# One chip, one core: y of a gated scan made transposed, two heads side by side, and turned back

## The chip, the core and the metric

The kernel runs on one core of a Trainium2 chip. The metric is the device time of one execution in microseconds (us). The kernel before took 645.53 us, the median of three runs (645.49 to 646.45).

TensorE multiplies: it holds a stationary operand (at most 128 rows by 128 columns), streams the columns of a moving operand past it, and writes to PSUM, a memory of 8 banks of 128 partitions. VectorE and ScalarE read PSUM and the on-chip memory, GpSimd and SyncE here mostly issue DMAs. The engines run by themselves and meet at semaphores.

## What is computed

Three stages, one after the other:

```
# 1. gated scan, for 2 batches x 8 heads, 768 steps, head size D = 48 (a is normalised first)
S_re, S_im = ar*S_re - ai*S_im + outer(k_t, v_t),  ar*S_im + ai*S_re
y_t = q_t @ S_re                                  # 48 numbers for each head and step
# 2. mixture of 8 experts over the 1536 rows x = (y of 8 heads side by side, 384 wide)
logits = x @ w_gate;  expert = argmax;  gate = softmax of the chosen one
out = gate * (relu(x @ w1[expert]) @ w2[expert])   # at most `capacity` rows an expert
# 3. RMS norm and a gated layer: (silu(xn @ w_gate) * (xn @ w_val)) @ w_out
```

## The kernel before, in words

The program is written engine by engine; each engine runs its own list in order, and the order of the work is what is written there. Before the scan the steps are cut into NC = 8 chunks of C = 96 steps. Products of the a's inside a chunk are folded into q and k, so that within a chunk y is a masked attention and between chunks a state of 96 x 56 a head (complex: R = 96 rows; 48 columns of v and 8 more, DW = 56) is carried. The 8 extra columns are v times the head's slice of the router's weights: y's columns 48 to 55 summed over the 8 heads are the logits.

The names: `QT` and `KTt` hold q and k transposed (96 rows, 96 steps a chunk and head), `VV` v with the 8 extra columns (96 steps x 56), `KS` a chunk's k by steps (loaded from DRAM, two buffers), `PR` the masked scores (96 x 96 a head, two buffers), `ST` the state (96 x 56 a head, two buffers), `SX`, `SA`, `SJ`, `SXR` its parts.

For chunk c TensorE's list is: the sums KS^T VV of 16 heads (L1425, banks 3 and 4, one bank a batch; waits for the state of the chunk before); the scores of chunk c+1 in four groups of four heads (L1391, banks 1, 2, 7 in turn; each group waits until VectorE has masked the one three before); the swap of the state's halves (L1437, two products a batch); then y of chunk c (L1452 to L1455): for each head PR^T VV and, from chunk 1 on, QT^T ST added to it. The output is 96 steps x 56 columns, from partition 0 on, 8 heads side by side in bank 5 (batch 0) or 6 (batch 1). In chunk 7 there are no sums, scores or swap. All of these are fp32 products; each leaves two records in the trace, while a turn (`pe.transpose`) leaves one.

VectorE's list for a chunk: the state before decay (L994), the mask of the first group of scores (L966), the logits of chunk c-1 (`scores_of`, L976: a sum over heads of columns 48 to 55 of banks 5 and 6), a split for the swap (L1004), a product (L1006), the masks of the other groups, the new state (L1013, L1018). ScalarE's: SX copied (L657, one a batch), y copied out (L663: columns 0 to 47 of each head to `XS`). SyncE's: the chunk's rows from XS to DRAM (L373), the next KS (L357), and ahead of the loop the first expert's W1 (L338) and W2 (L343; into `S2`, words 29184 to 32255 of each partition).

After the scan VectorE computes the routing from the logits (L1099 on), GpSimd gathers the rows of the first experts, and TensorE, VectorE and ScalarE run 8 experts (L1519, L1563) and the gated layer (L1519, L1605).

Ahead of the scan TensorE turns v and scores it (`turn`, L1346 and L1334) and then q and k (L1324, 128 rows and 96 stationary columns, 128 streamed, banks 0 to 5).

Of the kernel before, what the change touches and what calls it, by code (L numbers as in the profile page):

```python
# [5 lines left out]
def gated_scan_moe_glu_kernel(  # L6
# [41 lines left out]
    P = 128  # L48
# [58 lines left out]
    with ctx:  # L107
# [70 lines left out]
        SJ = region(9728, BH, DW, parts=R)  # L178
        XS = region(10624, 2, DM, parts=C)
        logit = region(13184, NX, E, parts=C)  # L180

        EG = P // BH
        EW = D // EG
# [48 lines left out]
        def routed(*shape, dt=fp32, parts=C):  # L232
# [37 lines left out]
            a_scaled prefix_prod prefix_done q_scaled k_scaled inv_squares q_turned q_evac k_turned k_evac k_evac_late  # L270
            ends_ready ends_turned ends_evac min_ready min_turned safe_ready
            kh_stored kh_stored_last ks_turned ks_evac sc_done sc_masked sums_done statex_ready sx_high sx_split swapped states_ready
            y_done y_evac tile_scored
            general_in general_sqrt general_sq general_out general_stored general_prep
            general_step general_tile general_turned general_evac general_scored
            logit_ready expo_ready onehot_ready counts_done marks_ready is_pos_ready is_pos_used
# [38 lines left out]
        def _(sp):  # L315
# [46 lines left out]
            fetch_ks(1)  # L362
            for half in range(2):
                fetch_w1(0, half)
            for half in range(2):
                fetch_w2(0, half)

            for c in range(NC):
                if 2 <= c + 1 < NC - 1:
                    fetch_ks(c + 1)  # L370
                for b in range(B):
                    sp.wait_ge(s["y_evac"], B * c + b + 1)
                    sp.dma_start(x_c[b, c], XS[:, b, :]).then_inc(x_store[b], 16)  # L373


            sp.wait_ge(s["onehot_ready"], 1)
# [161 lines left out]
        def _(act):  # L538
# [109 lines left out]
            def sx_half(b, half):  # L648
                return SXR[0:R, half, b * H * DW:(b + 1) * H * DW]

            for c in range(NC):
                if c < NC - 1:
                    for b in range(B):
                        act.wait_ge(s["statex_ready"], B * c + b + 1)
                        if c >= 1:
                            act.wait_ge(s["swapped"], B * (c - 1) + b + 1)
                        act.activation(sx_half(b, 0), SX[:, b * H:(b + 1) * H].rearrange("r n d -> r (n d)"),  # L657
                                       ACT.Copy).then_inc(s["sx_high"], 1)
                for b in range(B):
                    act.wait_ge(s["y_done"], B * c + b + 1)  # L660
                    if c >= 1:
                        act.wait_ge(x_store[b], 16 * c)
                    act.activation(XS[:, b, :].rearrange("p (n d) -> p n d", n=H),  # L663
                                   bank[5 + b][0:C, 0:H * DW].rearrange("p (n d) -> p n d", n=H)[:, :, 0:D],
                                   ACT.Copy).then_inc(s["y_evac"], 1)


            for b in range(B):
# [148 lines left out]
        def _(dve):  # L817
# [150 lines left out]
                                      causal[:].unsqueeze(1).broadcast_to([C, TG, C]), ALU.mult)\  # L968
                       .then_inc(s["sc_masked"], 1)

            def scores_of(c):

                for b in range(B):
                    dve.wait_ge(s["y_evac"], B * c + b + 1)
                    parts = bank[5 + b][0:C, 0:H * DW].rearrange("p (n d) -> p d n", n=H)[:, D:DW, :]
                    dve.tensor_reduce(logit[:, b * NC + c, :], parts, AX, ALU.add).then_inc(s["tile_scored"], 1)  # L976

            dve.wait_ge(s["ends_evac"], 2)
# [4 lines left out]
            for c in range(NC):  # L983
                if c < NC - 1:
                    if c == 0:
                        dve.wait_ge(s["kh_stored_last"], 16)
                    for b in range(B):
                        hb = slice(b * H, (b + 1) * H)
                        dve.wait_ge(s["sums_done"], B * c + b + 1)
                        summed = bank[3 + b][0:R, 0:H * DW].rearrange("r (n d) -> r n d", n=H)  # L990
                        if c == 0:
                            dve.tensor_copy(SX[:, hb], summed).then_inc(s["statex_ready"], 1)
                        else:
                            dve.tensor_tensor(SX[:, hb], summed, ST[:, c % 2, hb], ALU.add)\  # L994
                               .then_inc(s["statex_ready"], 1)
                    dve.wait_ge(s["statex_ready"], B * (c + 1))
                    if c + 1 < NC:
                        masks(c + 1, [0])
                    if c >= 1:
                        scores_of(c - 1)  # L1000
                    for b in range(B):
                        dve.wait_ge(s["sx_high"], B * c + b + 1)
                        bs = slice(b * H * DW, (b + 1) * H * DW)
                        dve.tensor_tensor(SXR[0:R, 1, bs], SX.rearrange("r n d -> r (n d)")[:, bs],  # L1004
                                          SXR[0:R, 0, bs].bitcast(fp32), ALU.subtract).then_inc(s["sx_split"], 1)
                    link(dve.tensor_tensor(SA, SX, A1c[:, :, c:c + 1].broadcast_to([R, BH, DW]), ALU.mult))  # L1006
                if 1 <= c < NC - 1:
                    masks(c + 1, range(1, HG))
                if c < NC - 1:
                    for b in range(B):  # L1010
                        hb = slice(b * H, (b + 1) * H)
                        dve.wait_ge(s["swapped"], B * c + b + 1)
                        link(dve.tensor_tensor(SJ[:, hb],  # L1013
                                               bank[3 + b][0:R, 0:H * DW].rearrange("r (n d) -> r n d", n=H),
                                               A2c[:, hb, c:c + 1].broadcast_to([R, H, DW]), ALU.mult))
                        if c >= 1:
                            dve.wait_ge(s["y_done"], B * c)
                        dve.tensor_tensor(ST[:, (c + 1) % 2, hb], SA[:, hb], SJ[:, hb], ALU.add)\  # L1018
                           .then_inc(s["states_ready"], 1)
                    dve.wait_ge(s["states_ready"], B * (c + 1))  # L1020
# [295 lines left out]
        def _(pe):  # L1316
# [24 lines left out]
            for g in range(NV // TG):  # L1341
# [7 lines left out]
                if g >= 1:  # L1349
                    v_scores(g - 1)  # L1350
            v_scores(NV // TG - 1)

            for g in range(NG):
                if g == 0:
# [47 lines left out]
            def score(t, scored):  # L1402
# [4 lines left out]
                                     start=(m == 0), stop=(m == KM - 1))  # L1407
                last.then_inc(scored, 1)

            pe.wait_ge(s["k_evac"], NG - LATE)  # L1410
            pe.wait_ge(s["k_evac_late"], LATE)
            for g in range(HG):
                group(0, g)
            for c in range(NC):
                if c < NC - 1:
# [4 lines left out]
                    for b in range(B):  # L1420
                        if c >= 1:
                            pe.wait_ge(s["states_ready"], B * (c - 1) + b + 1)
                        for h in range(H):
                            n = b * H + h
                            last = pe.matmul(bank[3 + b][0:R, h * DW:(h + 1) * DW], KS[:, c % 2, n, :],  # L1425
                                             VVc[:, n, c, :], start=True, stop=True)
                        last.then_inc(s["sums_done"], 1)
                if c + 1 < NC:
                    for g in range(HG):
                        group(c + 1, g)  # L1430
                if c < NC - 1:
                    for b in range(B):
                        pe.wait_ge(s["sx_split"], B * c + b + 1)
# [10 lines left out]
                for b in range(B):  # L1444
                    if c == 0 and b == 1:
                        pe.wait_ge(s["ends_evac"], 2)
                    if c >= 1:
                        pe.wait_ge(s["tile_scored"], B * (c - 1) + b + 1)
                    for h in range(H):
                        n = b * H + h  # L1450
                        y = bank[5 + b][0:C, h * DW:(h + 1) * DW]
                        last = pe.matmul(y, PR[:, c % 2, n, :], VVc[:, n, c, :], start=True, stop=(c == 0))  # L1452
                        if c >= 1:
                            last = pe.matmul(y, QTc[:, n, c, :], ST[:, c % 2, n, :], start=False, stop=True)  # L1454
                    last.then_inc(s["y_done"], 1)  # L1455


            pe.wait_ge(s["safe_ready"], 1)
# [176 lines left out]
```

## Time and profile before

| what | value |
|---|---|
| median of 3 runs | 645.53 us |
| profiled execution | 646.34 us |
| its span, first to last instruction | 644.6 us |
| mean granted TensorE clock | 0.955 |
| TensorE (PE) busy | 525.1 us, 81% |
| VectorE (DVE) busy | 404.1 us, 63% |
| ScalarE (ACT) busy | 265.7 us, 41% |
| GpSimd (POOL) busy | 61.2 us, 9% |
| DMA | 67.92 MB, mean 105 GB/s |

The profile is of one execution. PE are TensorE's products, PEld its loads of stationary operands, which run beside them. L1452 is line 1452 of the kernel. A line such as "L1452 PE MATMUL bank<-arena 96*96 96x56 f32 x256" reads: line, engine, operation, what it writes and reads (almost everything on chip lies in one tensor, `arena`), the stationary operand (rows*columns), the moving operand, and how many. A product's end is modelled and overlaps the next ones, so what a product costs in a row of them is the step from one start to the next, not its duration. Idle time of an engine that isn't the bottleneck costs nothing.

### The profile page before, as it was taken

What the parts mean: (1) busy time and instruction counts of PE and PEld (TensorE: products, weight loads), DVE (VectorE), ACT (ScalarE), POOL (GpSimd) and SP (SyncE); (2) the same over time, 40 slices, a digit from 0 to 9 for tenths busy, and PEclk for the clock granted to TensorE, in tenths of its full rate; (3) what the DMA queues carried; (4) which work ended last, traced back from release to release, by engine and by line L of the source; (5) the groups of instructions that cost most, each with busy time, mean ns of one, the idle gap of its engine ahead of it and who ended that gap; (6) DMA issues with size and microseconds to landing.
All of it is one profiled execution on the core that took longest, in us unless ns stands there. A gap on an engine that the chain in (4) does not pass through costs nothing.

```text
span 644.6 us, 9682 instructions
## 1 busy us (share of the span) xinstructions
PE 525.1 (81%) x3765; PEld 516.8 (80%) x3765; DVE 404.1 (63%) x696; ACT 265.7 (41%) x511; POOL 61.2 (9%) x82
## 2 busy tenths in 40 slices
PE   0039405049999995499999999999999999999998
PEld 0039404047999995399999999999999999999997
DVE  4999999997775774489978887565213413331321
ACT  4932127278211113167766667465014303511320
POOL 2000000000000000411571002121100010001000
PEclk9999997669999997599999999999999999999999
DMA  8990000114822311648889864521000000000001
GB/s 325 327 180 1 1 0 1 73 73 175 260 57 75 92 29 31 210 133 274 256 218 315 263 249 154 177 70 28 22 25 1 1 37 1 2 13 24 1 1 37
DMA packets 55740, 67.92 MB, mean 105 GB/s; under 512 B 27424, under 2 KB 45216, under 8 KB 55184
## 3 DMA queue, kind: packets, MB, share of 16 engines
q1 hardware_dynamic: 49712, 56.87, 29.0%
q0 software_dynamic: 2880, 7.30, 3.5%
q10 hardware_dynamic: 3104, 3.16, 1.4%
q8 instruction: 28, 0.46, 0.3%
q14 instruction: 16, 0.13, 0.1%
HBM read 53.14 MB, written 14.17 MB: 104 GB/s over the span
## 4 chain that ended last, share of the span: by engine, by line
PE 73%; DVE 4%; ACT 3%; DMA 1%; issue 1%; DVEq 0%; POOL 0%; POOLq 0%; ACTq 0%
PE bank L1519 34%; PE bank L1605 12%; PE bank L1563 10%; PE bank L1391 3%; PE bank L1452 3%; PE bank L1425 3%; PE bank L1454 3%; PE bank L1324 1%; ACT arena L610 1%; DMA arena<-x_scratch,src_i 1%; PE bank L1437 1%; PE bank L1528 1%; DVE arena L913 1%; PE bank L1538 1%; PE bank L1479 0%
## 5 line engine op out<-in xcount | busy, mean ns | idle before, releaser
L1300 DVE TENSOR_TENSOR HF<-arena,bank 128x384 f32<-128x384 f32 x48 | 26.6, 554 | 91.1 <-PE bank L1519 86.7
L1519 PE MATMUL bank<-XNT,WG 128*128 128x384 f32 x432 | 82.9, 335 | 0.0
L1519 PE MATMUL bank<-XNT,WV 128*128 128x384 f32 x432 | 82.6, 334 | 0.0
L798 ACT ACTIVATE arena<-bank 128x384 f32<-128x384 f32 x48 | 23.6, 492 | 134.7 <-PE bank L1519 134.6
L1519 PEld LDWEIGHTS bank<-XNT,WV 128*128 128x128 f32 x432 | 75.6, 188 | 0.0
L1605 PE MATMUL bank<-WO,HT 128*128 128x384 f32 x432 | 75.5, 334 | 0.0
L1519 PEld LDWEIGHTS bank<-XNT,WG 128*128 128x128 f32 x432 | 75.4, 188 | 0.0
L1605 PEld LDWEIGHTS bank<-WO,HT 128*128 128x128 f32 x432 | 74.9, 188 | 0.0
L1324 PE MATMUL bank<-ident,arena 128*96 128x128 f32 x192 | 28.2, 317 | 56.7 <-DVE arena L902 56.2
L1519 PE MATMUL bank<-XDT,W 128*128 128x256 f32 x576 | 72.9, 289 | 1.6 <-DVE XDT L1174 1.3
L1519 PEld LDWEIGHTS bank<-XDT,W 128*128 128x128 f32 x576 | 72.2, 197 | 2.2 <-issue 2.2
L1324 PEld LDWEIGHTS bank<-ident,arena 128*96 128x96 f32 x192 | 24.9, 148 | 59.8 <-DVE arena L902 32.4
L1563 PE MATMUL bank<-W,HT 128*128 128x384 f32 x384 | 68.8, 336 | 0.0
L1563 PEld LDWEIGHTS bank<-W,HT 128*128 128x128 f32 x384 | 66.3, 188 | 0.0
L1346 PE MATMUL bank<-ident,arena 96*104 96x96 f32 x64 | 13.5, 370 | 42.3 <-DMA arena<-in_moe_w_gate_dram 42.3
L1285 DVE COPY arena<-bank 128x384 f32<-128x384 f32 x12 | 6.7, 558 | 63.4 <-PE bank L1605 63.4
L1346 PEld LDWEIGHTS bank<-ident,arena 96*104 96x104 f32 x64 | 11.1, 227 | 42.2 <-issue 42.2
L756 ACT ACTIVATE W<-S 128x384 fp32r<-128x384 f32 x64 | 33.3, 520 | 28.0 <-DVE arena L1230 28.0
L1211 DVE TENSOR_TENSOR W<-S,W 128x384 fp32r<-128x384 f32 x64 | 35.5, 555 | 8.3 <-ACT W L756 8.3
L1452 PE MATMUL bank<-arena 96*96 96x56 f32 x256 | 39.9, 247 | 0.0
L1454 PE MATMUL bank<-arena 96*96 96x56 f32 x224 | 37.3, 248 | 0.0
L1452 PEld LDWEIGHTS bank<-arena 96*96 96x96 f32 x256 | 31.3, 165 | 0.6
(185 smaller groups left out, 847.5 us busy)
## 6 DMA issues: line engine op xcount, KB each, us to landing
S<-in_moe_w_dram SPq DMA_DIRECT2D x32, 768.0 KB, 5.7
kh_scratch<-arena SPq DMA_DIRECT2D x4, 1152.0 KB, 4.1
arena<-kh_scratch SPq DMA_DIRECT2D x6, 576.0 KB, 4.8
y_scratch<-arena ACTq DMA_DIRECT2D x16, 192.0 KB, 5.7
arena<-in_a_re_dram SPq DMA_DIRECT2D x4, 576.0 KB, 7.4
arena<-in_a_im_dram SPq DMA_DIRECT2D x4, 576.0 KB, 8.5
arena<-in_q_dram SPq DMA_DIRECT2D x4, 576.0 KB, 13.6
arena<-in_k_dram SPq DMA_DIRECT2D x4, 576.0 KB, 16.9
```

The source lines that it names most:

```text
L756: act.activation(W2[:, 0, f, :], S2[:, f, :], ACT.Copy).then_inc(s["w2_high"], 1)
L798: act.activation(SG[:, f % 2, :], bank[2 + f % 2][:, 0:TB], ACT.Silu)\
L1211: dve.tensor_tensor(W2[:, 1, f, :], S2[:, f, :], W2[:, 0, f, :].bitcast(fp32), ALU.subtract).then_inc(s["w2_ready"], 1)
L1300: dve.tensor_tensor(HF[:, f % 2, :], SG[:, f % 2, :], bank[4 + f % 2][:, 0:TB], ALU.mult)\
L1324: last = pe.transpose(bank[slot % 6][0:R, j * P:(j + 1) * P], src_b[:, g * TG + j].rearrange("p r d -> p (r d)"), ident[:])
L1346: last = pe.transpose(bank[g % 2][0:D + DW, j * C:(j + 1) * C], flat_v[:, at:at + D + DW], ident[0:C, 0:C])
L1391: last = pe.matmul(bank[SC_BANK[m % 3]][0:C, j * C:(j + 1) * C], KTc[:, g * TG + j, c, :], QTc[:, g * TG + j, c, :], start=True, stop=True)
L1452: last = pe.matmul(y, PR[:, c % 2, n, :], VVc[:, n, c, :], start=True, stop=(c == 0))
L1454: last = pe.matmul(y, QTc[:, n, c, :], ST[:, c % 2, n, :], start=False, stop=True)
L1519: last = pe.matmul(to, l, r, start=(n == 0), stop=(n == len(steps) - 1))
L1563: done = pe.matmul(bank[4 + j][:, 0:DM], HT[:, a, f, j * P:(j + 1) * P], W2[:, b, f, :], start=(f == 0 and k == 0), stop=(f == FT - 1 and ...
L1605: last = pe.matmul(bank[6 + n % 2][:, 0:DM], HT2[:, a, f, t * P:(t + 1) * P], WO[:, b, f, :], start=(f == 0 and k == 0), stop=(f == FT2 - ...
```

## The change

y is computed with the operands exchanged: the stationary operand is VV (or ST), 56 columns, and PR (or QT) is streamed, 96 columns. The output is y transposed, 56 columns of y by 96 steps. Two heads share a block of 96 PSUM columns: one writes partitions 0 to 55, the other 64 to 119. Four such blocks make a batch of 8 heads (bank 5 or 6). ScalarE copies the whole 128 x 384 block to a new buffer `YT` (two of 384 words, at word 29184, where `S2` lies). TensorE turns each of the four blocks back (`rows`) into bank 0: 96 steps x 128, heads 64 columns apart. From there ScalarE copies columns 0 to 47 of each head to XS (`rows_out`), and after it VectorE sums columns 48 to 55 (`scores_of`); both batches use bank 0, one after the other.

The order: the turns of batch 0 of chunk c-1 stand behind the sums of chunk c, those of batch 1 behind the scores of chunk c+1; those of the last chunk at the end. VectorE's `scores_of` is split likewise: batch 0 where it was, batch 1 behind the masks. ScalarE copies the rows of c-1 between SX and y of chunk c. Ahead of q's turns, two products by zeros clear banks 5 and 6 (partitions 56 to 63 and 120 to 127 are never written by y).

SyncE's loop runs one round later for the rows: in round c it issues the keys of chunk c+1 and then the rows of chunk c-1. W2 of expert 0 is loaded behind the loop, once the last turns are done.

```
+        YT = region(29184, B, H // 2, C)
...
@@ sync
-            for half in range(2):
-                fetch_w2(0, half)
-
-            for c in range(NC):
-                if 2 <= c + 1 < NC - 1:
-                    fetch_ks(c + 1)
-                for b in range(B):
-                    sp.wait_ge(s["y_evac"], B * c + b + 1)
-                    sp.dma_start(x_c[b, c], XS[:, b, :]).then_inc(x_store[b], 16)
+            for c in range(NC + 1):
+                if 2 <= c + 1 < NC - 1:
+                    fetch_ks(c + 1)
+                if c >= 1:
+                    for b in range(B):
+                        sp.wait_ge(s["x_evac"], B * (c - 1) + b + 1)
+                        sp.dma_start(x_c[b, c - 1], XS[:, b, :]).then_inc(x_store[b], 16)
+            sp.wait_ge(s["y_turned"], B * NC)
+            for half in range(2):
+                fetch_w2(0, half)
...
@@ scalar
+            def rows_out(c, b):
+                act.wait_ge(s["y_turned"], B * c + b + 1)
+                if c >= 1:
+                    act.wait_ge(x_store[b], 16 * c)
+                act.activation(XS[:, b, :].rearrange("p (n d) -> p n d", n=H),
+                               bank[0][0:C, :].rearrange("p (n d) -> p n d", n=H)[:, :, 0:D],
+                               ACT.Copy).then_inc(s["x_evac"], 1)
...
+                if c >= 1:
+                    for b in range(B):
+                        rows_out(c - 1, b)
                 for b in range(B):
                     act.wait_ge(s["y_done"], B * c + b + 1)
                     if c >= 1:
-                        act.wait_ge(x_store[b], 16 * c)
-                    act.activation(XS[:, b, :].rearrange("p (n d) -> p n d", n=H),
-                                   bank[5 + b][0:C, 0:H * DW].rearrange("p (n d) -> p n d", n=H)[:, :, 0:D],
-                                   ACT.Copy).then_inc(s["y_evac"], 1)
+                        act.wait_ge(s["y_turned"], B * (c - 1) + b + 1)
+                    act.activation(YT[:, b].rearrange("p m t -> p (m t)"), bank[5 + b][:, 0:H // 2 * C], ACT.Copy)\
+                       .then_inc(s["y_evac"], 1)
+            for b in range(B):
+                rows_out(NC - 1, b)
...
@@ vector
-            def scores_of(c):
+            def scores_of(c, batches=range(B)):
-                for b in range(B):
-                    dve.wait_ge(s["y_evac"], B * c + b + 1)
-                    parts = bank[5 + b][0:C, 0:H * DW].rearrange("p (n d) -> p d n", n=H)[:, D:DW, :]
+                for b in batches:
+                    dve.wait_ge(s["x_evac"], B * c + b + 1)
+                    parts = bank[0][0:C, :].rearrange("p (n d) -> p d n", n=H)[:, D:DW, :]
                     dve.tensor_reduce(logit[:, b * NC + c, :], parts, AX, ALU.add).then_inc(s["tile_scored"], 1)
...
                     if c >= 1:
-                        scores_of(c - 1)
+                        scores_of(c - 1, [0])
...
                 if 1 <= c < NC - 1:
                     masks(c + 1, range(1, HG))
+                    scores_of(c - 1, [1])
...
@@ tensor
             v_scores(NV // TG - 1)
+            for b in range(B):
+                pe.matmul(bank[5 + b][:, 0:H // 2 * C], ident[:], zeros[:, 0:H // 2 * C], start=True, stop=True)\
+                  .then_inc(s["y_cleaned"], 1)
...
+            def rows(c, b):
+                pe.wait_ge(s["y_evac"], B * c + b + 1)
+                if B * c + b >= 1:
+                    pe.wait_ge(s["x_evac"], B * c + b)
+                    pe.wait_ge(s["tile_scored"], B * c + b)
+                for m in range(H // 2):
+                    last = pe.transpose(bank[0][0:C, m * P:(m + 1) * P], YT[:, b, m, :], ident[:])
+                last.then_inc(s["y_turned"], 1)
...
+                if c >= 1:
+                    rows(c - 1, 0)
                 if c + 1 < NC:
                     for g in range(HG):
                         group(c + 1, g)
+                if c >= 1:
+                    rows(c - 1, 1)
...
                     if c >= 1:
-                        pe.wait_ge(s["tile_scored"], B * (c - 1) + b + 1)
-                    for h in range(H):
-                        n = b * H + h
-                        y = bank[5 + b][0:C, h * DW:(h + 1) * DW]
-                        last = pe.matmul(y, PR[:, c % 2, n, :], VVc[:, n, c, :], start=True, stop=(c == 0))
+                        pe.wait_ge(s["y_evac"], B * (c - 1) + b + 1)
+                    for m in range(H // 2):
+                        ys = [bank[5 + b][k * P // 2:k * P // 2 + DW, m * C:(m + 1) * C] for k in range(2)]
+                        ns = [b * H + 2 * m + k for k in range(2)]
+                        for y, n in zip(ys, ns):
+                            last = pe.matmul(y, VVc[:, n, c, :], PR[:, c % 2, n, :], start=True, stop=(c == 0))
                         if c >= 1:
-                            last = pe.matmul(y, QTc[:, n, c, :], ST[:, c % 2, n, :], start=False, stop=True)
+                            for y, n in zip(ys, ns):
+                                last = pe.matmul(y, ST[:, c % 2, n, :], QTc[:, n, c, :], start=False, stop=True)
                     last.then_inc(s["y_done"], 1)
+            for b in range(B):
+                rows(NC - 1, b)
```

## Rows read from the trace of the kernel before

**Rows 1.** The page: busy time, share of the span and instructions of each engine.

```profile
PE 525.1 (81%) x3765; PEld 516.8 (80%) x3765; DVE 404.1 (63%) x696; ACT 265.7 (41%) x511; POOL 61.2 (9%) x82
```

**Rows 2.** Busy us (count) of each engine by stretch, then clock, DMA share, GB/s.

```profile
183.70:195.40 11.70, 11.70 (x135) 11.53 (x134) 7.91 (x15) 2.13 (x4) 0.00 (x0) 1.00 0.31 78
...
247.80:268.20 20.40, 5.32 (x40) 3.34 (x40) 12.94 (x48) 6.07 (x13) 5.50 (x5) 0.56 0.37 111
268.20:644.60 376.40, 372.05 (x2334) 370.87 (x2334) 189.19 (x405) 159.11 (x356) 50.20 (x48) 0.99 0.32 102
```

**Rows 3.** TensorE in order of time: start us, length us, line, operands, count.

```profile
169.31 2.85 PE L1452 MATMUL bank<-arena 96*96 96x56 f32 x32
171.99 2.88 PE L1425 MATMUL bank<-arena 96*96 96x56 f32 x32
...
183.69 2.88 PE L1425 MATMUL bank<-arena 96*96 96x56 f32 x32
186.41 2.92 PE L1391 MATMUL bank<-arena 96*96 96x96 f32 x32
189.10 1.03 PE L1437 MATMUL bank<-SXR,swap_r 96*96 96x448 f32 x4
189.98 0.29 PE L1452 MATMUL bank<-arena 96*96 96x56 f32 x2
190.11 0.33 PE L1454 MATMUL bank<-arena 96*96 96x56 f32 x2
...
195.38 2.88 PE L1425 MATMUL bank<-arena 96*96 96x56 f32 x32
```

**Rows 4.** The same, at the turns of q.

```profile
145.00 0.38 PE L1361 MATMUL bank<-ident,a_end 128*96 128x128 f32 x2
145.21 0.27 PE L1364 MATMUL bank<-ident,end_min 128*1 128x128 f32 x1
145.32 2.78 PE L1324 MATMUL bank<-ident,arena 128*96 128x128 f32 x24
```

**Rows 5.** Groups in the scan: count | busy us, mean ns | idle before.

```profile
L1452 PE MATMUL bank<-arena 96*96 96x56 f32 x256 | 39.9, 247 | 0.0
L1454 PE MATMUL bank<-arena 96*96 96x56 f32 x224 | 37.3, 248 | 0.0
...
L1425 PEld LDWEIGHTS bank<-arena 96*96 96x96 f32 x224 | 19.6, 165 | 0.1
```

**Rows 6.** ScalarE in order of time, one chunk.

```profile
187.26 0.58 ACT L657 ACTIVATE SXR<-arena 96x448 fp32r<-96x448 f32 x1 [0.36 <-DVE arena L994]
192.86 0.49 ACT L663 ACTIVATE arena<-bank 96x384 f32<-96x384 f32 x1 [5.02 <-PE bank L1454]
```

**Rows 7.** The chain of waits in order of time: start us, us, what.

```profile
247.59 0.18 PE bank L1454 x2
...
248.31 0.22 DVE arena L976
```

**Rows 8.** VectorE in order of time, the same chunk.

```profile
187.85 0.34 DVE L976 TENSOR_REDUCE arena<-bank 96x8 f32<-96x64 f32 x2
...
191.70 0.61 DVE L1013 TENSOR_TENSOR arena<-bank,A 96x448 f32<-96x448 f32 x1
...
193.53 0.62 DVE L1018 TENSOR_TENSOR arena<-arena 96x448 f32<-96x448 f32 x1
```

**Rows 9.** The weights' landing buffer: count, duration ns, first and last start.

```profile
L756 ACT ACTIVATE W<-S x8: 514/517/518, 268.4 to 279.6; 128x384 fp32r<-128x384 f32 x8
...
L343 SPq DMA_DIRECT2D S<-in_moe_w_dram x4: 367/482/686, 160.0 to 280.7; - x4
...
DMA to landing us min/median/max: 4.2/4.7/11.5
```

**Rows 10.** TensorE between the turns of v and of q.

```profile
96.59 4.58 PE L1324 MATMUL bank<-ident,arena 128*96 128x128 f32 x24 [24.30 <-DVE arena L902]
```

**Rows 11.** As rows 2, from the scan's end on.

```profile
269.20:274.30 5.10, 5.08 (x24) 5.09 (x25) 1.74 (x5) 1.59 (x4) 0.56 (x1) 0.50 0.49 183
```

More of the change, by code:

```diff
@@ L272, in gated_scan_moe_glu_kernel @@
             kh_stored kh_stored_last ks_turned ks_evac sc_done sc_masked sums_done statex_ready sx_high sx_split swapped states_ready
-            y_done y_evac tile_scored
+            y_cleaned y_done y_evac y_turned x_evac tile_scored
             general_in general_sqrt general_sq general_out general_stored general_prep
```

## The prediction

> **What bounds the kernel now.** I began with the page's busy times, went on to the table by stretch, and then read the scan instruction by instruction. TensorE is busy for 525.1 of 644.6 us [rows 1]. The change lies in one stretch, the eight chunks of the scan from 158 to 248 us. In a middle chunk (183.7 to 195.4) TensorE is busy for the whole 11.70 us at full clock, while VectorE has 7.91 us of work and ScalarE 2.13 [rows 2]. So a chunk lasts as long as its products. Between the scan and the first expert lie 20.4 us that VectorE, GpSimd and a gather set (TensorE busy 5.3); from 268.2 on TensorE is busy for 372 of 376 us [rows 2]. What the scan loses or wins therefore goes through to the end, unless the clock or a late load changes it.
>
> A chunk on TensorE [rows 3]: 32 records of the sums (L1425, 2.72 us to the next line), 32 of the scores (L1391, 2.69), 4 of the swap (L1437, 0.88) and 64 of y (L1452, L1454) from 189.98 to 195.38, 5.40 us. Each fp32 product leaves two records. A y record thus costs 84.4 ns, and so does a sums record (2.72/32 = 85). What sets these 85 ns? Sums and y stream 56 columns, the scores 96, and all step alike; what they share is a stationary operand of 96 columns. The first two y records after the swap, whose weights had time to be loaded ahead, take 0.29 us for a pair where later pairs take 0.33 [rows 3]: with a record of 0.248 us that is a step of 0.04 to 0.05 against 0.08. So 56 streamed columns need about 48 ns and the load of 96 stationary ones needs 85. Streaming has its own price: the turns, 128 columns in one record, start 24 times in 2.78 us with 0.27 for the last one, (2.78 - 0.27)/23 = 109 ns [rows 4], 0.85 ns a column. By that, 96 columns stream in 82 ns.
>
> **The change part by part.**
> *The y products.* Operands swap sides: the stationary operand has 56 columns and 96 are streamed. The number of products stays, 256 + 224 = 480 records [rows 5]. A load takes 56/96 of 85, 50 ns; streaming takes 82. In one stream nothing is won. Only if the two heads, whose outputs lie at partitions 0 and 64, stream at the same time is a record cheaper: two records in 82, so 41 ns each, if loads overlap too; 50 if the loads follow one another. The order helps: both records of head A, then both of head B, so A's second can run beside B's first. The nearest row, the loads' step, never shows two loads at once, so I take 50; ends 41 and 85. Before: 7 x 5.40 + 2.68 (chunk 0, 169.31 to 171.99 [rows 3]) = 40.5 us. After: 480 x 0.050 = 24.0. Removed: 16.5 us.
>
> *The turning back.* 8 chunks x 2 batches x 4 turns = 64, each the shape of L1324's (128 rows, 96 stationary columns, 128 streamed) at 109 ns: 7.0 us added, all on TensorE's path. In chunks 1 to 6 they should start without waiting: the first four stand behind the sums, 2.7 us after y ended, and ScalarE's copy needs 0.49 [rows 6]; the other four stand behind the scores, another 2.7 us on, while the copy out and the row of logits they wait for need 0.49 + 0.22.
>
> *The last chunk and the tail.* In chunk 7 there are no sums or scores to hide behind. After y of chunk 6 ends (call it 0), the first turns issue until 0.44; ScalarE is on the second batch's copy until 0.69, copies the turned rows until 1.19, VectorE reduces until 1.44, and only then, at 1.5, may the second turns use bank 0: a wait of 1.06 us. At the end, y's last record is followed by its copy (to 0.69), the first rows out (to 1.21), their reduce (to 1.46), the second turns (from about 1.6 to 2.2), their copy (2.73) and reduce (2.98). Before, this tail is 0.94 us, from 247.59, where the step of y's last record ends, to the reduce's end at 248.53 [rows 7]. Of the 2.04 more, 0.88 are turns already counted; 1.16 are waits. Added: 2.2 us. Behind these waits VectorE's routing queues, and everything after it.
>
> *VectorE and ScalarE.* VectorE's first reduce of a chunk now waits for ScalarE's copy out of bank 0, which stands behind the second copy of SX (187.26 to 187.84 [rows 6]) and so ends at about 188.33; today the reduce starts at 187.85 [rows 8]. Behind it on VectorE queue the split (L1004) and, on TensorE, the swap. The split of the first batch would end at 189.2, while the swap moves from 189.10 to 189.98 by the turns ahead of it: 0.8 us to spare. The second reduce moves behind the masks. y's wait for the logits becomes one for ScalarE's copy of y, which ends a scores' length before.
>
> Today the new state of both batches is ready at 194.15, 5.05 us after the swap starts at 189.10, and that of the first at about 192.9 [rows 3, 8]. With the second turns (0.44) ahead of the swap VectorE gets that much lead and gives back one reduce, some 0.15: 3.5 and 4.75 us. TensorE reaches the next sums 0.88 + 3.2 = 4.1 us after the swap's start and their second half at 5.4, so nothing waits. At 41 ns a record it is 3.5 and 4.9: about 0.1 us of wait a chunk. ScalarE gains 16 copies of 0.49 us, in a chunk where it is idle for 9.5 of 11.7 [rows 2].
>
> *SyncE.* The load of expert 0's W2 (2 issues, 0.48 us each in the middle [rows 9]) moves from 160 us to behind the last row stores, which would be at about 241. W2 is first read at 268.4, so about 261 after the change; the longest landing of these weights is 11.5 us, so it is there by 254 and costs nothing, and it lies ahead of the gather. If it did come late, ScalarE would stand before L756 with the expert's products behind it. The next keys are issued before the preceding row stores instead of after them: earlier than now, when no sums wait for them. Zero.
>
> *Clearing banks 5 and 6.* Two products of 384 columns, 4 records x 0.33 us = 1.3 us (2.6 at half clock), fall where TensorE waits 24.3 us for VectorE's L902 [rows 10]. Zero.
>
> *The clock.* In the gap behind the scan it falls (0.56 on average [rows 2]), and the first 5.1 us of the expert's products, 24 of them, run at half, 1.2 GHz [rows 11]. All of it shifts with the scan; where the rise falls against the products can move by up to that half, so I allow 1.5 us either way and take zero.
>
> **Sum:** -16.5 + 7.0 + 2.2 = -7.3 us. The profiled execution took 646.34 (span 644.6), so 639.0; it lies 0.8 above the median of the three runs, and from 645.53 the same step gives 638.2.
>
> A rule of the Trainium skill that speaks against the change: "TensorEngine Tiling (Array Packing)", Key Properties, says that a change of tiling mode drains the array. Here no row shows such a change for certain. The nearest is L1364, a turn with one stationary column between turns with 96: it starts 0.11 us after the one before and the next starts 0.11 after it, the ordinary step [rows 4].
> What a drain would cost follows from rows alone: a record lasts 0.248 us and its successor starts after 0.085, so emptying the array costs 0.16; 8 stretches of y, entered and left, 16 x 0.16 = 2.6 us.
>
> **Rivals.**
> (a) *The halves stream one after the other* (the other side). Place: the y stretch of each chunk; price: a record stays at 82 to 85 ns, so nothing is removed and 7.0 + 2.2 = 9.2 are added: 654.7. It decides from a step of (40.5 - 9.2)/480 = 65 ns upward. For it: every pair of records of the scan starts at least one load or one stream apart. Against it: no product before writes anything but partitions from 0 on, so the trace has had no occasion to show it.
> (b) *Loads of the halves overlap as well*: 41 ns, 480 x 0.041 = 19.7, removed 20.8, less 6 x 0.1 of VectorE: -11.0, so 634.5. For it: the loads of the next product already lie under the running one. Against it: 85 ns loads in a row.
> (c) *Each change of width drains the array*: -7.3 + 2.6 = -4.7, 640.8.
> (d) *In halves a load isn't hidden under a product*: 82 + 50 = 132 ns a record, 480 x 0.132 = 63.4, so +22.9 + 9.2 = +32: 677.6. Against it: loads of 165 ns start every 85 under products of 248, in the sums for one [rows 3, 5].
> The Trainium skill, "TensorE: Matmul & The Clock Gate", Part 3, says that a weight load overlaps a running matmul only if its row group differs. All of these products use the same 96 rows, and by [rows 3, 5] they overlap; in this trace the rule doesn't hold for the whole array, and for halves no run here shows it.
> (e) *It does little*: the halves overlap in part, at some 65 ns, and the sum is near nothing: 645.5.
>
> **From cases to numbers.** Forecast 0.40, (a) 0.24, (b) 0.20, (c) 0.08, (d) 0.05, (e) 0.03. 0.2% (1.3 us) is about what a measurement of this kernel can tell from no change. Faster: 0.40 + 0.20 + 0.08 = 0.68; same 0.03; slower 0.24 + 0.05 = 0.29. The likeliest case's own range is 635 to 642. The range reaches from (b) with the clock's 1.5 us, 633, to (a), 655; it leaves out (d) and the far ends.
>
> **What would show it.** Right: the y stretch of a middle chunk takes about 3.2 us with steps that alternate between near zero and about 82 to 100 ns; eight turns of 109 ns a chunk without a gap; a chunk of about 10.4 us; the last reduce about 3 us after y's last record. Wrong: y steps of 82 to 85 ns throughout (a), of 130 (d), a hole of 0.16 us ahead of and behind each y stretch (c), sums that wait for VectorE's L1018, or an L756 that waits for a DMA.

## The result, and the profile after

The changed kernel takes 638.1 us, the median of four runs (636.7 to 638.53), beside 645.58 us for the kernel before in the same series (645.49 to 646.45): ratio 0.9874, 95% interval [0.986, 0.9887]. Forecast were 638.2 and a range of 633 to 655. The profiled execution is the fastest of the four, 636.7 us with a span of 635.0, so the two profiles lie 9.6 us apart where the medians lie 7.5 apart. Which part of that belongs to the change is the main question below.

The first views are the page's busy row of TensorE, then the table by stretch (a middle chunk from sums to sums, the routing, the rest; columns as in [rows 2], engines in the page's order).

```profile
PE 516.4 (81%) x3833; PEld 503.1 (79%) x3833; DVE 403.9 (64%) x696; ACT 273.3 (43%) x527; POOL 62.8 (10%) x82
```

```profile
180.68:190.73 10.05, 10.05 (x143) 9.51 (x141) 7.91 (x16) 3.00 (x6) 0.00 (x0) 1.00 0.37 88
238.80:260.00 21.20, 5.32 (x40) 3.35 (x40) 13.43 (x50) 6.29 (x13) 5.94 (x6) 0.53 0.68 207
260.00:634.95 374.95, 371.61 (x2334) 370.44 (x2334) 188.39 (x404) 158.71 (x354) 51.40 (x48) 0.99 0.32 101
```

Against [rows 1, 2]: TensorE has 68 records more and 8.7 us less work. A middle chunk takes 10.05 us instead of 11.70, still without a gap on TensorE and at full clock, and VectorE has the same 7.91 us of work in it. Behind the scan the table is nearly the old one, except for DMA (0.68 against 0.37: W2 now lands there).

The same chunk on TensorE in order of time answers to [rows 3]; L1455 are the sums, L1437 the turns, L1411 the scores, L1471 the swap, L1487 and L1490 the two products of y.

```profile
180.68 2.92 PE L1455 MATMUL bank<-arena 96*96 96x56 f32 x32
183.44 0.60 PE L1437 MATMUL bank<-ident,arena 128*96 128x128 f32 x4
183.88 2.88 PE L1411 MATMUL bank<-arena 96*96 96x96 f32 x32
186.60 0.60 PE L1437 MATMUL bank<-ident,arena 128*96 128x128 f32 x4
186.96 1.05 PE L1471 MATMUL bank<-SXR,swap_r 96*96 96x448 f32 x4
187.94 0.38 PE L1487 MATMUL bank<-arena 96*56 96x96 f32 x4
188.15 0.34 PE L1490 MATMUL bank<-arena 96*56 96x96 f32 x4
188.31 0.34 PE L1487 MATMUL bank<-arena 96*56 96x96 f32 x4
188.48 0.34 PE L1490 MATMUL bank<-arena 96*56 96x96 f32 x4
...
190.46 0.34 PE L1490 MATMUL bank<-arena 96*56 96x96 f32 x4
190.73 2.92 PE L1455 MATMUL bank<-arena 96*96 96x56 f32 x32
```

A line of y now holds four records, two in each half, and the next begins 0.165 us later: 41 ns a record where it was 84.4. A record still lasts 246 ns; twice as many are under way. The 64 records of a chunk take 187.94 to 190.73, 2.79 us instead of 5.40. Seams show at both ends of the stretch. The first line lasts 0.21 us to the next instead of 0.165, and the last 0.27 (190.46 to 190.73). The swap ahead of y takes 0.98 us instead of 0.88. Between the sums, the turns and the scores, all of full width, there is none: from the sums to the swap it is 6.28 us (180.68 to 186.96) where it was 5.41, and the 0.87 more are eight turns of 109 ns. Eight turns stand where they were expected, each four 0.36 to 0.44 us. From the swap's start to the next sums it was 6.28 us and is 3.77.

The groups in the scan (count | busy us, mean ns | idle before) answer to [rows 5]:

```profile
L1487 PE MATMUL bank<-arena 96*56 96x96 f32 x256 | 20.4, 249 | 0.0
L1490 PE MATMUL bank<-arena 96*56 96x96 f32 x224 | 18.5, 246 | 0.0
...
L1490 PEld LDWEIGHTS bank<-arena 96*56 96x56 f32 x224 | 12.3, 130 | 0.0
L1437 PE MATMUL bank<-ident,arena 128*96 128x128 f32 x64 | 9.7, 274 | 1.9 <-DVE arena L992 1.9
```

The busy time of y is 38.9 us where it was 77.2, with 480 records in both. The turns' whole idle time, 1.9 us, is the two waits of the last chunk: none of the other 56 turns waits for anything. The four groups of turns at the end, the first two behind y of chunk 6 and the last two behind y of chunk 7:

```profile
230.91 0.64 PE L1437 MATMUL bank<-ident,arena 128*96 128x128 f32 x4
232.54 0.61 PE L1437 MATMUL bank<-ident,arena 128*96 128x128 f32 x4 [0.99 <-DVE arena L992]
...
235.87 0.64 PE L1437 MATMUL bank<-ident,arena 128*96 128x128 f32 x4
237.44 0.61 PE L1437 MATMUL bank<-ident,arena 128*96 128x128 f32 x4 [0.92 <-DVE arena L992]
```

The chain of waits at the end of the scan (start us, us, what) answers to [rows 7]:

```profile
235.61 0.17 PE bank L1487 x4
...
235.94 0.59 PE bank L1437 x4
236.53 0.02 issue
236.55 0.49 ACT arena L659
...
237.07 0.23 DVE arena L992
...
237.44 0.63 PE bank L1437 x4
238.06 0.02 issue
238.09 0.50 ACT arena L659
...
238.61 0.22 DVE arena L992
```

Turn, copy, reduce, and once more, because the second turn writes the bank that the first reduce reads: from 235.87, where the turns start, to 238.83 are 2.96 us; the forecast was 2.98.

From the first sums to the last reduce the scan took 85.55 us (162.98 to 248.53) and takes 76.09 (162.74 to 238.83): 9.46 less. What follows, from the last reduce to the end, took 396.06 and takes 396.12. So in these two profiles the whole gain is the scan's, and it is 2.2 us more than forecast.

### The profile page after: what moved, and what is told of

It reads as the page before. It is cut to its first block, busy times and chain, and to the rows that moved or that the text cites. A ratio compares the mean times of both kernels' runs of the same rounds, so it can differ in the third digit from the quotient of the medians.

```text
span 635.0 us, 9863 instructions
## 1 busy us (share of the span) xinstructions
PE 516.4 (81%) x3833; PEld 503.1 (79%) x3833; DVE 403.9 (64%) x696; ACT 273.3 (43%) x527; POOL 62.8 (10%) x82
## 4 chain that ended last, share of the span: by engine, by line
PE 72%; DVE 4%; ACT 3%; DMA 1%; issue 1%; DVEq 0%; POOL 0%; POOLq 0%; ACTq 0%
PE bank L1557 34%; PE bank L1643 12%; PE bank L1601 11%; PE bank L1411 3%; PE bank L1455 3%; PE bank L1487 2%; PE bank L1490 1%; PE bank L1341 1%; PE bank L1437 1%; DMA arena<-x_scratch,src_i 1%; ACT arena L613 1%; PE bank L1471 1%; PE bank L1566 1%; DVE arena L929 1%; PE bank L1576 1%
## 5 line engine op out<-in xcount | busy, mean ns | idle before, releaser
L1601 PE MATMUL bank<-W,HT 128*128 128x384 f32 x384 | 68.8, 336 | 0.0
L1601 PEld LDWEIGHTS bank<-W,HT 128*128 128x128 f32 x384 | 66.3, 188 | 0.0
L1228 DVE TENSOR_TENSOR W<-S,W 128x384 fp32r<-128x384 f32 x64 | 35.5, 554 | 8.1 <-ACT W L772 8.1
L1184 DVE TENSOR_TENSOR W<-S,W 128x384 fp32r<-128x384 f32 x64 | 30.7, 553 | 1.6 <-ACT W L723 1.6
L473 POOL DMA_INDIRECT arena<-x_scratch,src_i x16 | 17.5, 1094 | 140.3 <-DVE src_i L1156 94.5
L774 ACT ACTIVATE HT<-bank 128x256 fp32r<-128x256 f32 x64 | 24.5, 382 | 15.1 <-PE bank L1557 15.0
```

The lines of the kernel that those rows point to most:

```text
L774: act.activation(HT[:, 0, f, :], bank[f % 4][:, 0:MW], ACT.Relu).then_inc(s["h_high"], 1)
L1184: dve.tensor_tensor(W1[:, 1, :, fs], S1[:, :, fs], W1[:, 0, :, fs].bitcast(fp32), ALU.subtract).then_inc(s["w1_ready"], 1)
L1228: dve.tensor_tensor(W2[:, 1, f, :], S2[:, f, :], W2[:, 0, f, :].bitcast(fp32), ALU.subtract).then_inc(s["w2_ready"], 1)
L1601: done = pe.matmul(bank[4 + j][:, 0:DM], HT[:, a, f, j * P:(j + 1) * P], W2[:, b, f, :], start=(f == 0 and k == 0), stop=(f == FT - 1 and ...
```

## Experiments

Each time is a median, beside runs of the kernel before on the same chip; "the scan" is the stretch just named.

**The changed kernel again**, unchanged.

> The changed kernel again, unaltered. The two profiled executions differ by 9.6 us in their span, the medians of the runs by 7.5. If the changed kernel has a stretch whose length varies from one execution to the next (the gap between the scan and the first expert, or how late the clock rises there), this profile shows that stretch at another length than the first one, and the median comes out at 638 +- 1. If the 9.6 us are what the change is worth, the median comes out near 636.

Measured: 637.47 us (636.76 to 638.72) against 646.08, ratio 0.9861 [0.984, 0.9883]. The scan takes 76.09 us again, to the hundredth, and the stretch behind it 397.07, 1 us more than in the first profile. The scan is fixed and the stretch behind it scatters; medians of few runs carry that scatter.

**Same half side by side.** All heads of one half first, then those of the other: same products, same operands, only the neighbours in time change.

```
-for m in range(H // 2):
-    for y, n in zip(ys, ns):          # half 0, half 1
-        matmul(y, VVc, PR)
-    for y, n in zip(ys, ns):
-        matmul(y, ST, QTc)
+for k in range(2):                    # the half
+    for m in range(H // 2):
+        matmul(y, VVc, PR)
+        matmul(y, ST, QTc)
```

> The same products with the same narrow stationary operands, but all of a batch's heads of one half of the array first, then those of the other, so that neighbours never lie in different halves. Theory (the halves stream at the same time): a record steps by the 82 ns that 96 columns take, a y stretch of chunks 1 to 7 takes 5.3 us instead of 2.8 and that of chunk 0 2.7 instead of 1.45, so 7 x 2.5 + 1.2 = 18.7 us more than the changed kernel: 655 to 657, slower than before by some 10 us. Rival (the narrow stationary operand alone makes a record cheap): steps stay at 41 ns on the mean and the time at 638.

Measured: 650.81 us, ratio 1.0071 [1.0047, 1.0095]: slower than before. The period is 11.84 us, the scan 89.11. TensorE in order of time, where the first half of batch 0 ends:

```profile
191.89 0.33 PE L1489 MATMUL bank<-arena 96*56 96x96 f32 x2
192.06 0.38 PE L1487 MATMUL bank<-arena 96*56 96x96 f32 x4
192.22 0.38 PE L1489 MATMUL bank<-arena 96*56 96x96 f32 x4
192.44 0.33 PE L1487 MATMUL bank<-arena 96*56 96x96 f32 x2
```

Inside a half two records take 0.165 us, 82 ns each, nearly as before the change (84.4): the shorter operand alone wins next to nothing, and the gain is the pairing. The total is 4 to 6 us under what I expected, and the two lines with x4 say why. They hold the last head of one half and the first of the other. L1487 of the second head starts before L1489 of the first, which is ahead of it in the list. So wherever the half changes, two heads run together, and a half of 16 records takes 1.04 us (191.02 to 192.06) instead of 1.32. I had charged all 64 records with 82 ns.

**Half the columns.** Only 48 of the 96 columns of PR and QT are streamed, so half of y is left out.

```
-matmul(y, VVc, PR[:, c % 2, n, :])        # and QTc
+matmul(y, VVc, PR[:, c % 2, n, 0:C // 2])
```

> The changed kernel with 48 instead of 96 columns streamed in each product of y; half of y is left out, so only the scan's steps are read, not the total. In the changed kernel a pair of records, one a half, starts every 82 ns. Theory (the streams set that, and the two halves' loads run side by side): the step of a pair falls towards the 50 ns of one load of 56 columns, a y stretch from 2.8 to 1.6 or 1.7 us. Rival (two loads in a row of 41 ns each happen to make the same 82): it stays at 82 and 2.8 us.

Measured: one run, 640.15 us, of which only the steps matter. TensorE in order of time, and the table's row for what follows:

```profile
178.35 0.27 PE L1487 MATMUL bank<-arena 96*56 96x48 f32 x4
178.45 0.27 PE L1490 MATMUL bank<-arena 96*56 96x48 f32 x4
178.56 0.27 PE L1487 MATMUL bank<-arena 96*56 96x48 f32 x4
...
180.78 1.45 PE L1455 MATMUL bank<-arena 96*96 96x56 f32 x15 [0.82 <-DVE arena L1035]
```

```profile
182.00:188.00 6.00, 6.00 (x44) 5.97 (x44) 2.78 (x6) 1.53 (x3) 0.00 (x0) 0.58 0.11 30
```

Four records, two in each half, take 0.103 us: 52 ns a pair. So with 96 columns it is the streaming, not the loads, that sets the 82 ns. One load of 56 columns was estimated at 50 ns from the load of 96; by that estimate two loads one after the other would make a pair 100, and the loads of the two halves run beside each other. No run measures one such load alone. The rest of this run shows the floor: with y shorter still, the sums arrive before VectorE's new state and wait 0.82 us (L1035). Where the clock is full, a chunk from sums to sums takes 9.84 to 9.91 us beside the changed kernel's 10.05, though its y is some 1.1 us shorter. The granted clock fell twice, to 0.58 on average from 182 to 188 us (that chunk takes 12.26 us) and to 0.51 from 234 to 242, and so the scan takes 78.63 us, 2.5 more than in the changed kernel. What made the clock fall is not shown: waits of 0.74, 0.75 and 0.75 us in the later chunks of this run left it at 1.00.

**More seams.** One full-width turn (128 columns, read by nobody) after the second head pair of each batch and chunk: 16 more round trips out of the halves and back, 24 stretches in halves instead of 8.

```
 for m in range(H // 2):
+    if m == 2:
+        pe.transpose(bank[5 + b][:, 384:512], ident[:], ident[:])
```

> The changed kernel with one more turn, of constants, 128 columns wide, in the middle of each batch's y. The y stretch of the changed kernel begins and ends with about 0.1 us more than the step. Theory (each change between full width and halves costs 0.1 us): the step over such a turn is about 0.109 + 0.2 = 0.3 us, 16 of them 4.9 us. Rival (the 0.1 us belong to what stands before and behind y, waits or the long swap): 0.11 to 0.15 us each, 1.7 to 2.4 us in all.

Measured: one run, 644.4 us; the scan takes 82.57 us, 6.48 more, 0.405 for each turn. TensorE in order of time:

```profile
190.21 0.34 PE L1489 MATMUL bank<-arena 96*56 96x96 f32 x4
190.38 0.34 PE L1492 MATMUL bank<-arena 96*56 96x96 f32 x4
190.65 0.33 PE L1485 MATMUL bank<-ident 128*128 128x128 f32 x1
190.91 0.38 PE L1489 MATMUL bank<-arena 96*56 96x96 f32 x4
191.11 0.34 PE L1492 MATMUL bank<-arena 96*56 96x96 f32 x4
```

The last line of halves takes 0.27 us instead of 0.165, the turn 0.26 instead of 0.109, the first line after it 0.20 instead of 0.165. The turn's own 0.109 taken off, a round trip costs 0.30 us; a change of width is not free, and rival (c)'s cost is real. That the array empties at a seam is not shown by itself; the price fits the 0.32 us (2 x 0.16) that (c) had for a stretch.

**W2 of expert 0, moved by itself** in the kernel before, and **moved back** in the changed one. The second needs another place for YT, since the changed kernel puts it where W2 lands: the first chunk's columns of KTt, which are no longer read.

```
-YT = region(29184, B, H // 2, C)
+YT = region(13824, BH, NC, C)[:, 0:B * H // 2, 0, :]
...
+for half in range(2): fetch_w2(0, half)     # again ahead of the rows' stores
```

> The kernel before, with nothing but the load of expert 0's W2 moved behind the loop of row stores. Prediction's step: zero, 645.5 +- 0.3. Rival (the late load delays the landing of the last rows and the instruction fetch of ScalarE, whose routing work then starts 4 us later against the end of the scan, as in the changed kernel's profile): ScalarE's first split of W1 starts 3 to 5 us later after the last row of logits, and the first expert's product up to 2 us later, 646 to 647.5.

> The changed kernel with YT laid into columns of KTt that chunk 0 has left free, and the load of W2 back at its old place ahead of the loop. Prediction's step: no difference to the changed kernel, 638. Rival (the late load costs time behind the scan): ScalarE's first split of W1 follows the last row of logits by 4.9 us as in the kernel before instead of 10.5, and the time is 1 to 2 us below the changed kernel, 636 to 637.

Measured: late in the kernel before 646.65 against 646.08, ratio 1.0009 [0.9997, 1.0022], no difference that this shows; ScalarE's first split of W1 follows the last reduce by 5.2 us (4.9 without the move), so the rival's 3 to 5 us more did not come. Early in the changed kernel 636.4 (635.87 to 637.13) against 637.47 of the changed kernel in the same series; the scan takes 76.09 us in both, and the first split follows the last reduce by 8.1 us, between the 4.9 and the 10.5 expected. Not clear by itself, so I ran the pair again on another chip, and then with YT's place held fixed:

> The changed kernel a second time, beside the kernel with expert 0's W2 loaded early (next). In the three pairs so far the late load stood 0.57, 1.07 and 0.58 us above the early one, none of them clear alone. If the late load costs something, this kernel is 0.5 to 1.1 us above the next one here too; if it costs nothing, the two differ by less than 0.3 us or the other way.

> The changed kernel with expert 0's W2 loaded early, a second time: 0.5 to 1.1 us below the run before it if the late load costs, within 0.3 us of it if it costs nothing. The scan itself, from the first sums to the last row of logits, is 76.1 us in both under either theory.

> The changed kernel with YT in the columns of KTt that are no longer read, and W2 loaded late as in the changed kernel: against the next run only the place of the W2 load differs, against the changed kernel only the place of YT. If the late load is what costs, this kernel is 0.6 to 1.6 us above the next one and its second gather lands 8.9 us or more after the list of rows is written. If the place of YT is what gave those 0.6 to 1.6 us, the two are within 0.4 us of each other. The scan is 76.1 us in both.

> The same YT with W2 loaded early, a third time: 636 to 637 us, the second gather landing 7.8 to 8.5 us after the list of rows is written. Under the theory that the late load costs, 0.6 to 1.6 us below the run before it; under the theory that YT's place is what counts, within 0.4 us.

Measured, late and early: 638.4 (636.99 to 639.02) and 636.79 (636.29 to 637.22); with the same YT 637.72 (636.41 to 638.15) and 637.33 (636.11 to 639.01). With the pair of the next experiment (0.58) late is slower five times out of five, by 0.57, 1.07, 1.61, 0.39 and 0.58 us. The pair with YT held fixed is under the 0.6 us that I had asked for, and just inside the 0.4 that I had set for YT's place, so it does not settle whether the load or YT's place costs. The profiles show where the stretch behind the scan differs. From the first expert's second set of products (L1601 here) to the end they take 363.8 to 363.9 us (364.3 in one run of the next experiment). What varies in the changed kernels is the first set, from 10.77 us at a mean clock of 0.84 to 11.97 at 0.75, and the gather of the tokens' rows on the chain of waits (start us, us, what), here in the changed kernel's run on the second chip and, next fence, in the run beside it with W2 early.

```profile
251.97 7.95 DMA arena<-x_scratch,src_i
```

```profile
251.81 5.92 DMA arena<-x_scratch,src_i
```

That piece takes 6.36, 7.02, 7.95, 6.10 and 5.88 us in the five profiles of a changed kernel with W2 late, and 5.29, 5.92, 7.44 and 5.46 in the four with W2 early: means 6.7 and 6.0, overlapping. Two pairs go the other way: in the one with YT held fixed it is 6.10 late and 7.44 early (I had expected a gather that lands later with the late load), and in the kernel before 5.50 late and 5.87 early. The load of W2 itself has landed by then: from 247 to 251 us the DMA share is 0.01 in the first profile of the changed kernel. So a cost of some 0.4 to 1.6 us is likely, all five medians having one sign, but it is not shown; that it sits in the gather isn't shown either, and its cause is open.

**The tail.** In the last chunk the turns of chunk 6's second batch go behind y of chunk 7's first batch, and a second bank (4, free by then) takes the second batch's turns, so that turns wait for no reduce; y of a batch then waits for the state of that batch alone. The code is shortened here. Run as it is, and with W2 early.

```
+def TURN_BANK(c, b): return 4 if c >= NC - 2 and b == 1 else 0
...
-if c >= 1: rows(c - 1, 1)                  # ahead of the swap, in every chunk
+if 1 <= c < NC - 1: rows(c - 1, 1)
 for b in range(B):                         # y
+    if c == NC - 1 and b == 1: rows(c - 1, 1)
```

> The changed kernel with the last chunk's order altered: the turns of chunk 6's second batch stand between the two batches of y of chunk 7, and the second batch's turns of chunks 6 and 7 go into bank 4, free by then, so that they wait neither for ScalarE nor for VectorE to be through with bank 0. Theory of the prediction (the two waits, 1.06 us in chunk 7 and 1.16 us in the tail, lie on the path): y of chunk 7 ends about 4 us after y of chunk 6 instead of 4.96, the last row of logits comes about 2.1 us after y's end instead of 2.96, together 1.8 us less, about 636 to 636.5. Rival (VectorE's state work of chunk 6 or ScalarE's copies end last there anyway): less than 0.5 us.

> The altered end and W2 loaded at its old place, in one kernel. If both are independent of each other the scan is as with the altered end alone, 1.8 us shorter than in the changed kernel, and the stretch behind it as with the early W2: 634.5 to 635.5. If the early W2's 636.4 was scatter of the gather, it comes out as with the altered end alone.

Measured: 635.81 (635.18 to 637.05), ratio 0.9834 [0.9816, 0.9853], and with W2 early 635.23 (634.55 to 635.65), ratio 0.9825 [0.9809, 0.9841]. The scan takes 74.32 us, 1.77 less than in the changed kernel. TensorE of the first of the two in order of time:

```profile
231.22 0.64 PE L1444 MATMUL bank<-ident,arena 128*96 128x128 f32 x4
231.79 0.38 PE L1496 MATMUL bank<-arena 96*56 96x96 f32 x4
...
233.25 0.64 PE L1444 MATMUL bank<-ident,arena 128*96 128x128 f32 x4
...
235.29 1.30 PE L1444 MATMUL bank<-ident,arena 128*96 128x128 f32 x8
```

No idle time is left in brackets, and the last eight turns follow one another. The last reduce ends at 237.36, 2.07 us behind 235.29 where it was 2.96. The version with both edits has the lowest median of all; the 0.58 us between the two are not clear by themselves.

## Why the prediction came out right

The number was right and its parts were not all. By the prediction's own steps:

- **y products: direction and mechanism right, the size off.** Two heads do stream at once. The term that was mis-sized goes back to "the nearest row, the loads' step, never shows two loads at once, so I take 50". The loads of the two halves do not hold the pair up (52 ns a pair with half the columns), and a record costs 41 ns, the end I gave to rival (b): 480 x 0.041 = 19.7, so 20.8 removed instead of 16.5. A row of a kernel that uses the whole array could not say how the halves load. The Trainium skill, "TensorEngine Tiling (Array Packing)", Key Properties, says that different tiles can load and multiply in parallel. The steps of 41 ns agree for multiplying, and the half-column run agrees for loading by the estimate of one load; the prediction used only an earlier line of that list.
- **The width change: taken at nothing, and it costs.** The swap's 0.10 us, the first line's 0.04 and the last line's 0.10 come to some 0.24 us for each of the 8 stretches, 1.9 us in all; rival (c) had 2.6. I read L1364 [rows 4] as a change of width without a seam. It is a single turn with one stationary column, and it shows nothing on halves.
- Together y and its seams removed 7 x 2.51 + 1.12 (chunk 0) = 18.7 us, not 16.5. Rivals (b) and (c) were both true, partly cancelling; I had given them to different worlds and to neither the likeliest.
- **Turns: right.** 109 ns each, no wait in chunks 1 to 6. A middle chunk is 1.64 us shorter: 2.51 less 8 x 0.109.
- **Last chunk and tail: right.** The second turns of the last chunk start 1.63 us after the first (230.91 to 232.54; forecast 1.5), and the tail is 2.96 (2.98). The run with the second bank gave back 1.77 us of the 2.2, so these were real waits and could be avoided.
- **VectorE: right in the states' time, and closer to the edge than I said.** Its rows in the chunk shown, L1035 writing the new state of each batch:

```profile
189.78 0.62 DVE L1035 TENSOR_TENSOR arena<-arena 96x448 f32<-96x448 f32 x1
...
190.97 0.62 DVE L1035 TENSOR_TENSOR arena<-arena 96x448 f32<-96x448 f32 x1
```

  Ready 3.44 and 4.63 us after the swap's start (3.5 and 4.75 forecast); the sums start at 3.77. The 0.1 us of wait that I had added for 41 ns did not come, because the seams put the sums off; only 0.33 us are left.
- **SyncE: "zero" may be wrong by about 1 us; not settled.** I priced the W2 load by when it lands against when it is read, and that was right: expert 0 waits for no W2. Nothing waits for a key in the scan either. What I did not look at is the gather that comes after the load. In the five pairs the late load goes with 0.4 to 1.6 us more.
- **Clearing the banks, and the clock: right.** TensorE's idle time ahead of the turns of q is 21.52 us where it was 24.30 [rows 10], and the scan begins no later. The first expert's products run at half clock for 4.15 us where it was 5.1 in these two profiles.

The account closes for the scan: 18.7 less 7.0 of turns and 2.2 of waits is 9.5, and 9.46 us were measured instead of 7.3. The medians fell by 7.5, 8.6 and 7.2 in the three series of the changed kernel, so 0.9 to 2.3 us were lost behind the scan, where the profiles vary in the gather and the clock's rise; the moved load is a likely but unshown part. With W2 early (and YT elsewhere) they fell by 9.7, 8.8 and 8.9. So 638.2 was met partly by luck: y was priced too dear, and the loss behind the scan, priced at nothing, took about as much back. Rival (a) failed on the spot: its 82 ns came back only when neighbours shared a half, and even then the total was 650.8, not 654.7.

## What to carry to other kernels

In this kernel two fp32 products whose outputs fit 64 partitions cost the time of one (82 ns a pair) when they are issued alternately to the two halves; issued half by half, they win only where the halves meet. Each stretch in halves pays for its entry and exit (0.24 us here), so keep the stretches long, and look at which engine's chain then sets the end: here 0.33 us of slack were left on VectorE. A moved load should be priced against the transfers behind it too, not only against its own reader; and a last round without work to hide behind wants its own buffer (1.77 us here).

## What the runs showed of the hardware that was not expected

- A product for the free half started ahead of an earlier one in the list for the busy half: in the half-by-half run L1487 of the next half (192.06) before L1489 of the last head (192.22). The Trainium skill, "TensorE: Matmul & The Clock Gate", Part 3, says that matmuls start and end strictly in program order; in that run the starts do not.
- Two loads of 56 columns, one a half, fit into 52 ns, beside 50 estimated for one load: by that estimate they run beside each other.
- Leaving the halves for one full-width turn and coming back costs 0.30 us beyond the turn's 0.109.
- A wait of TensorE inside the scan did not by itself decide the clock. In the half-column run the granted clock went to 0.50 behind the wait of 0.82 us, and stayed at 1.00 after later ones of 0.74 and 0.75; in the changed kernel it stayed at 1.00 up to 240 us, through the waits of 0.99 and 0.92 us in the last chunk.
